# An attention and two-MLP kernel on one core: the second token chunk prepared inside the last head, second-MLP passes of 3, 2, 2, 2, 3 pairs, and engine orders written out

### What is the reference?

```python
def _attn_ref(q, k, v, centroids):          # q, k, v (2, 8, 768, 64), centroids (8, 16, 64)
    scale = 1.0 / np.sqrt(D)
    q_n, k_n, c_n = (x / (np.linalg.norm(x, axis=-1, keepdims=True) + 1e-06) for x in (q, k, centroids))
    q_assign = np.argmax(np.einsum('bhsd,hcd->bhsc', q_n, c_n), axis=-1)
    k_assign = np.argmax(np.einsum('bhsd,hcd->bhsc', k_n, c_n), axis=-1)
    mask = q_assign[:, :, :, None] == k_assign[:, :, None, :]
    scores = np.where(mask, scale * np.matmul(q, k.transpose(0, 1, 3, 2)), -1000000000.0)
    attn = np.exp(scores - np.max(scores, axis=-1, keepdims=True))
    attn = attn / (np.sum(attn, axis=-1, keepdims=True) + 1e-09)
    return np.matmul(attn, v)

def _moe_ref(x, w_in, w_out):               # (1536, 512) x (512, 2048) x (2048, 512)
    h = x @ w_in
    g = np.where(h >= 1, h, np.where(h <= -1, 0.0, (h + 1) ** 2 / 4.0))
    return g @ w_out

def _moe2_ref(x, w_gate, w_val, w_out, rms_g):   # (512, 1536) twice, then (1536, 512)
    rms = np.sqrt(np.mean(x * x, axis=-1, keepdims=True) + 1e-06)
    xn = x / rms * rms_g
    g = xn @ w_gate
    return (g * (1.0 / (1.0 + np.exp(-g))) * (xn @ w_val)) @ w_out
```

### Which lines change?

- `BLOCKS2` makes the passes of the second MLP 3, 2, 2, 2 and 3 pairs instead of 3, 3, 3, 3. The pairs stay 12, and so do the steps (60), the products and the three weight buffers; the order of loads follows. There is one more pass, so one more round of adding the down products to the result.
- The second token chunk is prepared largely within the last head, in parts (`PARTS`): whatever the first 15 heads yield is summed, rounded and split there, the part of the last pair of heads afterwards. The second weight pair is loaded and split one block earlier. The SBUF layout of the attention phase is rearranged so that these tiles do not lie over tiles still in use.
- `down(0)` follows `up(1)` and `down(1)` follows `up(2)`; before, both followed `up(1)`.
- Between the MLPs the sum of squares is taken on TensorE after `down(s)` and into bank B, the waits of `up` for the norm's banks stand before single sub-products and no longer at its head, ScalarE copies the sums out before the square root, and the adding of squares moves from GpSimd to VectorE.
- The orders of ScalarE, VectorE and GpSimd for steps 0 to 6 and 19 to 32 (GpSimd: for all) are written out operation by operation.

```diff
--- before.py
+++ after.py
@@ -80,9 +80,9 @@
         C0 = region(3072)
         A0 = region(0)
         U10 = region(2 * WE * 4)
+        T10 = region(2 * TE * 4)
+        G0 = region(2 * 2 * 2 * CH * 4)
         S0 = region(21 * HC * 4)
-        G0 = region(2 * 2 * 2 * CH * 4)
-        T10 = region(2 * TE * 4)
         T20 = region(2 * TE * 4)
         U20 = region(2 * WE * 4)
         assert at[0] <= nc.sbuf_usable_end
...
@@ -167,10 +162,15 @@
         tpair = attention("tpair", [P, S], F32, HB)
         rsb = attention("rsb", [P, S], F32, HB)
         cb = attention("cb", [P, NH, 4 * NC], F32R, NH * 4 * NC * 4)
+        osb = [attention(f"osb{i}", [P, S], F32, HB) for i in range(2)]
+        eqb = attention("eqb", [P, 2 * NT, NC], F32, 768)
+        eqr = attention("eqr", [P, 2 * NT, NC], F32, 768)
         assert aat[0] <= nc.sbuf_usable_end
-        osb = [place(f"osb{i}", [P, S], F32, O10, i * HB) for i in range(2)]
-        eqb = place("eqb", [P, 2 * NT, NC], F32, O10, 2 * HB)
-        eqr = place("eqr", [P, 2 * NT, NC], F32, O10, 2 * HB + 768)
+        vnat = place("vnat", [P, 2, NT, D], F32, O10)
+        stage = place("stage", [2 * NC, S], F32R, O10, HB)
...
@@ -369,8 +373,9 @@
         block = ctx.enter_context(nc.Block())
         ATT = NH // 2
 
+        BLOCKS2 = (0, 3, 5, 7, 9, 12)
         GROUPS = [(0, [2 * b, 2 * b + 1]) for b in range(NP1 // 2)] + \
-                 [(1, [NP1 + 3 * b + i for i in range(3)]) for b in range(NP2 // 3)]
+                 [(1, [NP1 + i for i in range(a, b)]) for a, b in zip(BLOCKS2, BLOCKS2[1:])]
         STEPS = [(mlp, c, pairs, q) for mlp, pairs in GROUPS for c in range(NCH) for q in pairs]
         NS = len(STEPS)
         NG = NCH * len(GROUPS)
@@ -381,15 +386,8 @@
         GATES = NP1 * NCH
         BANK_A, BANK_B, BANK_C, BANK_D = (bank(i) for i in (0, 1, 4, 5))
         Y = (2, 3, 6, 7)
-        SQUARES_AT = (21, 23, 25)
-        SUMS_AT = (22, 25, 27)
-        NORM_AT = (23, 26, 28)
-        SPREAD_AT = (23, 27, 30)
-        SPLIT_AT = {(22, 0): (3, 0, 2), (22, 1): (3, 2, 1), (23, 0): (3, 3, 2), (23, 1): (3, 5, 2),
-                    (24, 0): (4, 0, 2), (24, 1): (4, 2, 1), (25, 1): (4, 3, 2), (26, 0): (4, 5, 2),
-                    (27, 0): (5, 0, 2), (27, 1): (5, 2, 1), (28, 0): (5, 3, 2), (29, 0): (5, 5, 2)}
-        HIGH_AT = {(22, 0): (3, 0, 3), (23, 0): (3, 3, 4), (24, 0): (4, 0, 3), (25, 1): (4, 3, 2), (26, 0): (4, 5, 2),
-                   (27, 0): (5, 0, 3), (28, 0): (5, 3, 2), (29, 0): (5, 5, 2)}
+        NORM_AT = (22, 25, 27)
+        SPREAD_AT = (23, 26, 28)
         J_ORDER = (0, 4, 6, 1, 2, 3, 5)
...
@@ -421,6 +419,13 @@
             return {0: part(c, 0, 0), 4: part(c, 1, 0), 6: part(c, 1, 1)}.get(j, traw[c][:, j])
 
         T_SUM = {1: 1, 2: 2, 3: 3, 5: 4}
+        TURN = {0: 0, 2: 1, 3: 2, 4: 3, 5: 4}
+        PARTS = ((0, None), (4, None), (2, None), (6, 0), (1, 0), (3, 0), (5, 0), (1, 1), (3, 1), (5, 1), (6, 1))
+        PART_AT = {j: max(i for i, (k, _) in enumerate(PARTS) if k == j) for j in range(PROD)}
+        PART_SUM = {(2, None): 1, (1, 0): 2, (3, 0): 3, (5, 0): 4, (1, 1): 5, (3, 1): 6, (5, 1): 7}
+
+        def some(ap, r):
+            return ap if r is None else ap[:, r]
 
...
@@ -471,9 +476,14 @@
                 sp.dma_start(o2raw[f % NO2][:, :], w_out2[f * P:(f + 1) * P, :]).then_inc(out_loaded[f % NO2], 16)
 
             def blk(n, u, fixed, pair):
+                if fixed == NH - 2:
+                    sp.wait_ge(qk_transposed, NH)
+                    sp.wait_ge(assignment_products, NH)
+                    sp.wait_ge(qk_assembled[1], filled(NH - 1, 1, DMAS))
+                    load_up(1)
                 if fixed == NH - 1:
-                    sp.wait_ge(scores_done, NT * NH)
-                    load_up(1)
+                    sp.wait_ge(v_split, NH)
+                    load_out1(1)
                 if on(fixed, "msk"):
                     h, s = n + 2, u
                     apart(sp)
@@ -506,23 +516,42 @@
 
             blocks(sp, blk)
             sp.wait_ge(attention_written, 2 * ATT)
-            load_out1(1)
             load_up(2)
-            for q in range(2, NP1, 2):
-                load_up(q + 1)
-                load_out1(q)
-                load_out1(q + 1)
-                load_up(q + 2)
-            load_up(NP1 + 1)
-            load_up(NP1 + 2)
-            for q in range(NP1, NP1 + 6):
-                load_out2(q)
-            for q in range(NP1 + 3, NP1 + NP2, 3):
-                for i in range(3):
-                    load_up(q + i)
-                if q + 3 < NP1 + NP2:
-                    for i in range(3):
-                        load_out2(q + 3 + i)
+            load_up(3)
+            load_out1(2)
+            load_out1(3)
+            load_up(4)
+            load_up(5)
+            load_out1(4)
+            load_out1(5)
+            load_up(6)
+            load_up(7)
+            load_out1(6)
+            load_out1(7)
+            load_up(8)
+            load_up(9)
+            load_up(10)
+            load_out2(8)
+            load_out2(12)
+            load_out2(9)
+            load_out2(10)
+            load_out2(11)
+            load_out2(13)
+            load_up(11)
+            load_up(12)
+            load_up(13)
+            load_out2(14)
+            load_up(14)
+            load_out2(15)
+            load_out2(16)
+            load_up(15)
+            load_up(16)
+            load_out2(17)
+            load_out2(18)
+            load_out2(19)
+            load_up(17)
+            load_up(18)
+            load_up(19)
             for c in range(NCH):
                 for m in range(TPC):
                     i = c * TPC + m
@@ -686,12 +715,6 @@
                     pe.wait_ge(reciprocals_copied, ATT)
                 else:
                     pe.wait_ge(corner_copied, s)
-                for i, at in enumerate(NORM_AT):
-                    if s == at + 1:
-                        pe.wait_ge(rms_taken, i + 1)
-                for i, at in enumerate(SPREAD_AT):
-                    if s == at + 1:
-                        pe.wait_ge(inverse_copied, i + 1)
                 if c == 0:
                     pe.wait_ge(up_split, PIECES * (q + 1))
                 prep = 3 * mlp + c
@@ -700,10 +723,18 @@
                                                    (BANK_A, False), (BANK_C, False), (BANK_D, False))):
                     if fresh and prep == 0:
                         pe.wait_ge(first_t_low, J_AT[j] + 1)
+                    elif fresh and prep == 1:
+                        pe.wait_ge(second_low, PART_AT[j] + 1)
                     elif fresh:
-                        pe.wait_ge(t_low, PROD * (prep - 1) + J_AT[j] + 1)
+                        pe.wait_ge(t_low, PROD * (TURN[prep] - 1) + J_AT[j] + 1)
                     if s and j in (1, 2):
                         pe.wait_ge(combined, 6 * (s - 1) + 4 + j)
+                    if j == 2 and s - 1 in SPREAD_AT:
+                        pe.wait_ge(inverse_copied, 2 * SPREAD_AT.index(s - 1) + 1)
+                    elif j == 3 and s - 1 in SPREAD_AT:
+                        pe.wait_ge(inverse_copied, 2 * SPREAD_AT.index(s - 1) + 2)
+                    elif j == 3 and s - 1 in NORM_AT:
+                        pe.wait_ge(sums_taken, NORM_AT.index(s - 1) + 1)
                     if j == 4:
                         pe.wait_ge(snapped, s + 1)
                     elif j > 4:
@@ -750,36 +781,32 @@
 
             def sum_squares(c, s):
                 pe.wait_ge(sums_low, c + 1)
-                pe.wait_ge(corner_copied, s + 1)
+                pe.wait_ge(combined, 6 * s + 4)
                 for m in range(TPC):
                     for i, x in enumerate((sumh, suml)):
-                        last = pe.matmul(BANK_A[:, HC + 2 * m:HC + 2 * m + 2], x[:, m * P:(m + 1) * P], ones[:, 0:2],
+                        last = pe.matmul(BANK_B[:, HC + 2 * m:HC + 2 * m + 2], x[:, m * P:(m + 1) * P], ones[:, 0:2],
                                          start=(i == 0), stop=(i == 1))
                 last.then_inc(squares_summed, 1)
 
             def spread_inverse(c, s):
                 pe.wait_ge(rms_inverse, c + 1)
-                pe.wait_ge(corner_copied, s + 1)
-                pe.wait_ge(combined, 6 * s + 4)
+                pe.wait_ge(combined, 6 * s + 6)
                 for m in range(TPC):
-                    last = pe.transpose(bank(m // 2)[:, HC + m % 2 * P:HC + (m % 2 + 1) * P],
+                    dst = (BANK_D, BANK_B)[m // 2]
+                    last = pe.transpose(dst[:, HC + m % 2 * P:HC + (m % 2 + 1) * P],
                                         zt[c][:, m:m + 1].to_broadcast([P, P]), ident[:, :])
-                last.then_inc(inverse_spread, 1)
+                    if m % 2:
+                        last.then_inc(inverse_spread, 1)
 
             for s in range(NS + 1):
                 if s < NS:
                     up(s)
+                if s > 0:
+                    down(s - 1)
```

(512 more changed lines are left out.)

357 lines of the change are left out of this document (232 added, 125 removed).

### Where does the old version spend its time?

One profiled execution on the slowest core, in us unless ns is written; L12 is line 12 of the kernel. 1 busy time (PEld: TensorE's weight loads), 2 busy tenths in 40 slices (PEclk: granted clock), 3 DMA queues, 4 the chain that ended last, 5 costly groups with the idle time before them and its releaser, 6 DMA issues. The chain is left out here.

```text
span 881.5 us, 15255 instructions
## 1 busy us (share of the span) xinstructions
PE 819.9 (93%) x5341; PEld 745.3 (85%) x5341; DVE 638.8 (72%) x1195; ACT 495.5 (56%) x885; POOL 409.4 (46%) x362
## 2 busy tenths in 40 slices
PE   4899999999999869999999998888998998999898
PEld 4788888888887769998998987777988997999897
DVE  4799889889887676576566668786665676678565
ACT  3788888778887655655655667655432222222221
POOL 0134523326556671463354439884195079039100
PEclk9999999999999989999999998899999999999999
DMA  6766465475331100100200200110020030010002
GB/s 139 180 165 135 100 152 129 95 158 124 83 71 43 58 0 25 66 7 25 72 1 25 72 1 25 48 49 0 26 84 1 1 95 14 2 48 25 25 36 84
DMA packets 65506, 54.92 MB, mean 62 GB/s; under 512 B 30112, under 2 KB 52640, under 8 KB 65440
## 3 DMA queue, kind: packets, MB, share of 16 engines
q1 hardware_dynamic: 65440, 54.06, 24.6%
HBM read 27.30 MB, written 3.15 MB: 35 GB/s over the span
## 5 line engine op out<-in xcount | busy, mean ns | idle before, releaser
L713 PE MATMUL ps<-th,wh 128*128 128x256 f32 x840 | 244.6, 291 | 30.1 <-ACT snap L897 11.8
L713 PE MATMUL ps<-tl,wh 128*128 128x256 f32 x840 | 242.3, 289 | 0.0
L713 PE MATMUL ps<-th,wl 128*128 128x256 f32 x840 | 242.3, 288 | 0.0
L713 PEld LDWEIGHTS ps<-th,wh 128*128 128x128 f32 x840 | 165.5, 197 | 37.4 <-issue 15.4
L713 PEld LDWEIGHTS ps<-tl,wh 128*128 128x128 f32 x840 | 165.9, 197 | 2.0
L713 PEld LDWEIGHTS ps<-th,wl 128*128 128x128 f32 x840 | 165.7, 197 | 0.0
L1079 DVE TENSOR_SCALAR_CACHE_REDUCE sf<-ps 128x768 f32<-128x768 f32 x96 | 91.2, 951 | 27.2 <-PE ps L559 26.2
L1353 POOL TENSOR_TENSOR wl<-wraw,wh 128x448 fp32r<-128x448 f32 x80 | 103.7, 1326 | 1.5
L806 ACT ACTIVATE pth<-ps 128x512 fp32r<-128x512 f32 x144 | 84.4, 589 | 30.3 <-PE ps L583 18.2
L816 ACT ACTIVATE pbuf<-sf,minn 128x768 f32<-128x768 f32 x96 | 89.7, 934 | 19.8 <-DVE sf L1079 19.6
L1334 POOL TENSOR_TENSOR wraw<-corner,wraw 128x256 f32<-128x256 f32 x20 | 17.9, 896 | 175.6 <-DMA wraw<-in_moe_w_val 106.8
(11 more groups left out here) (130 smaller groups left out, 1784.7 us busy)
## 6 DMA issues: line engine op xcount, KB each, us to landing
q<-atile SPq DMA_DIRECT2D x32, 192.0 KB, 3.3
k<-atile SPq DMA_DIRECT2D x32, 192.0 KB, 3.6
o1raw<-in_moe_w_out SPq DMA_DIRECT2D x8, 512.0 KB, 3.8
nat<-in_q SPq DMA_DIRECT2D x16, 192.0 KB, 3.8
nat<-in_k SPq DMA_DIRECT2D x16, 192.0 KB, 4.0
q<-btile SPq DMA_DIRECT2D x16, 192.0 KB, 3.2
k<-btile SPq DMA_DIRECT2D x16, 192.0 KB, 4.0
vnat<-in_v SPq DMA_DIRECT2D x16, 192.0 KB, 3.6
```

What stands on the lines that cost most here:

```text
L713: last = pe.matmul(dst[:, 0:HC], a[w][:, j, kt, :], b[c][:, j, kt, :], start=(opened and kt == 0 and i == 0), stop=(kt == KH - 1 and i == ...
```

### How long did it take before?

| | |
|---|---|
| Median of 3 runs | 884.11 us (880.26 to 885.94) |
| Profiled execution, its own time | 883.33 us |
| Its span | 881.5 us |
| Busy PE / DVE / ACT / POOL | 819.9 / 638.8 / 495.5 / 409.4 us |
| Mean granted TensorE clock | 0.977 |

### What was predicted before the run?

The prediction took TensorE to bound the kernel through both MLPs; gains of 12 + 17 + 8 less 2 us gave 35 us, so 884 becomes 849 us, between 838 and 865.

### Did it help?

Faster: a run takes 4.1% less time than it did.

The changed kernel takes 847.61 us (median of 4 runs, 845.96 to 848.38) against 884.84 us before on the same chip: a ratio of 0.9591, with a 95% interval of 0.9561 to 0.9622.

The account below looks back on a forecast made before the run.

Parts of the forecast that it names:

- a cost: More GpSimd and ScalarE work inside the last two heads, plus one more VectorE round reading out down banks: 2 us.
- the turns of passes: Second MLP: three turns lose about 14.5 us to late GpSimd weight splitting and half-clock restarts; 12 us expected back.
- between the MLPs: From 349.10 to 617.09 us, 27 us lost; 17 expected back, as sums, norm and preparation still chain and GpSimd is nearly full.
- the start of the first MLP: A 6.0 us wait plus half-clock stretch cost about 10.5 us before 338.60, a few more ahead; 8 us expected back.
- The basis: Both MLPs: TensorE bounds, undisturbed steps take 10.50 us (first) and 7.78 (second); only time beyond these can be won.
- What was to make the kernel slower: Long written orders and two-pair passes add waits and clock drops, some 4 us at a dozen places: near 895 us; slower 0.03.

### Why was the prediction right, and which of its terms was not?

The forecast was 849 us from 884, made of three gains and a cost: 12 us at the turns of passes, 17 us between the MLPs, 8 us at the start of the first MLP, less 2 us. The kernel takes 847.6 us. The traces give 15.2, 10.0 and, with the cost taken off, 11.2 us. The three places were forecast rightly, and so was the mechanism at the turns and at the start; between the MLPs the limit was another than forecast. That the total fell within 1.4 us was in part luck, since a gain sized 7 us too large was made up by two sized too small. The main cause of the gain is that TensorE no longer stands still or runs at half clock where its input came late, most of all at the turns of passes in the second MLP (where one pass ends and the next begins): the new pass sizes alone took the kernel before from 883.0 to 868.3 us.

**The basis held.** TensorE sets the time through both MLPs and its work did not change: a step of the second MLP still takes 7.78 us, one of the first 10.50. The time came from idle and half-clock stretches: TensorE idled 21.4 us less, its busy time fell by 15.0 us with the same number of instructions while its mean granted clock went from 0.977 to 0.998, and the attention phase gave nothing (the first up product starts at 285.2 before and 285.7 after).

**The turns of passes: 15.2 us against 12 forecast; the largest single part.** With three pairs per pass and three weight buffers the low parts of the third weight pair came late from GpSimd at every turn: TensorE waited 9.9 us in four waits, the longest 3.1, and often ran on at half clock behind them. With passes of 3, 2, 2, 2, 3 no such wait is left. Put into the kernel before by itself, the pass sizes took it from 883.0 to 868.3 us; taken out of the changed kernel, they cost 11.8 us by the medians (12.8 us from step 29 to the end) and brought the waits back (0.9, 2.6, 3.1 and 3.1 us). The forecast expected 12 back of the 14.5 us lost there; practically all of it came, as no such wait remained and the added round of emptying banks on VectorE did not delay TensorE.

**The start of the first MLP: 11.2 us net against 8, less 2 for work inside the heads.** Two things carry it. With the second chunk prepared after the last head and all other orders kept, TensorE waited 4.7 us for its low parts and 2.9 us for sums queued behind them; step 5 (counted from 0) came 7.1 us later and the kernel took 853.9 us, 6.3 more. The rest matches what order alone is worth: in the kernel before, ScalarE had two emptied banks and three conversions standing ahead of the snapshot, its copy of a bank that TensorE waits for. Moving that snapshot and two sums of VectorE forward in the kernel before, and nothing else, cut the 6.0 us wait to 2.1, brought step 5 4.3 us forward, and took 3.6 us off the median (ratio 0.9956, interval 0.9939 to 0.9972), although in the profiled execution the lead was gone again by step 29. Preparing the second chunk inside the last head made TensorE start the first MLP later: at 285.7, 286.5 and 287.5 us in three profiles of kernels that do so, and at 285.2 to 285.3 in four that do not. So this cost 0.4 to 2.3 us, and the forecast had put 2 us for all costs together.

**Between the MLPs: 10.0 us against 17. This term was mis-sized, and for a reason the forecast did not name.** It was forecast that sums, norm and preparation would form a chain and GpSimd would be nearly full. GpSimd was nearly full, but the engine that held TensorE up was VectorE, slowed by GpSimd. Up to step 24 the change won 9.3 us: before, TensorE stood for 3.1 us in step 23, waiting for a sum of VectorE, and 2.9 us at the head of step 24, where all waits for the norm stood, and ran much of that stretch at half clock (granted clock 0.66 from 547 to 560 us); now the longest wait there is 0.8 us. From step 24 to step 29 it won 0.7: 53.3 us where five undisturbed steps (four of 7.78 us, and one of 10.50 because a down product of the first MLP falls into it) need 41.6. These are the stretches of the changed kernel there (busy time of each engine in 10 us):

```profile
540.00:550.00 10.00, 8.02 (x45) 7.38 (x44) 10.00 (x12) 6.14 (x12) 8.63 (x8) 0.83 0.23 79
550.00:560.00 10.00, 8.85 (x52) 7.53 (x51) 10.00 (x10) 4.56 (x8) 9.92 (x8) 1.00 0.04 3
560.00:570.00 10.00, 7.21 (x48) 6.33 (x47) 9.90 (x15) 2.25 (x5) 10.00 (x9) 1.00 0.20 77
570.00:580.00 10.00, 10.00 (x75) 9.46 (x74) 6.70 (x15) 9.27 (x18) 0.55 (x1) 1.00 0.01 2
```

The columns are TensorE, its weight loads, VectorE, ScalarE, GpSimd, the clock, and DMA. For 30 us VectorE (third) has hardly a gap and GpSimd (fifth) few, while TensorE idles 5.9 us of them; when GpSimd rests, from 570 us, VectorE does 15 operations in 6.7 us instead of 10 to 15 in 10, and TensorE is full. VectorE is not only full of work: it is slowed. Its 128x512 operations with both operands in SBUF take 1.1 to 1.8 us from 536 to 570 us, beside a busy GpSimd, and 0.68 us while it rests; sums with an operand in PSUM take 0.41 us (256 columns) or 0.68 us (512) throughout. The Trainium skill, page "SBUF — State Buffer", section "SBUF: two separate sides", has the rule: VectorE and GpSimd share one pair of SBUF ports as an exclusive lock, and a VectorE operation with two SBUF inputs is held up by a GpSimd operation that reads SBUF. The trace agrees: in the MLPs of the changed kernel 72 such operations took over 1.0 us, and every one of them ended 0.53 to 0.55 us after a GpSimd operation that had been running beside it, as if its own work began only then. With part of GpSimd's work left out between the MLPs, so that it was busy 19.2 instead of 32.5 of 34 us (the low parts of the weights of pairs 9 and 10 and of the output weights of pairs 8 to 13, TensorE's work unchanged in number and shape), many of these operations fell to 0.68 us, VectorE was busy 36.9 instead of 47.4 us in steps 24 to 29, these steps took 45.3 instead of 53.0 us, and the kernel took 840.4 us in its one run. Two other kernels with the changed kernel's orders there needed 49.6 and 49.9 us for the same steps, so 4 to 8 us are held by VectorE waiting for GpSimd. That is the larger part, and perhaps all, of the 7 us that were forecast there and did not come.

**What was to make the kernel slower did not occur.** The forecast had the long written orders and the two-pair passes make new waits at a dozen places. The new waits are few and short: the longest of the whole MLP part is 2.0 us, against 6.0 before.

What stays open: whether moving the adding of squares from GpSimd to VectorE helped or hurt was not tried by itself, nor the down products that now alternate with the up products at the start. No run shows how much of the 9.3 us ahead of step 24 belongs to the moved waits and how much to the written-out orders.

### What carries over to other kernels?

Where one engine prepares blocks for another in rotating buffers, count from the freeing of a buffer to its next use: with three buffers, a pass of two blocks leaves one ready ahead and hid a turn that a pass of three could not (14.7 us here, for one more round of reading out results that never made TensorE wait). An engine that executes its list strictly in order should have the operation that the bottleneck waits for ahead of everything merely useful; read that from the releaser of the longest wait. When VectorE is the limit, look at what GpSimd does at the same moment before moving work between the two: VectorE's operations with two operands in SBUF wait for GpSimd's here, and with VectorE's work left alone, thinning GpSimd's gave 4 to 8 us of a stretch of 50 to 53.

### What did the runs show of the hardware that was not expected?

- A VectorE sum or difference of 128x512 with two SBUF operands took 0.68 us alone, mostly 1.1 to 1.8 us beside a busy GpSimd, and up to 2.2 us in single cases; with a PSUM operand there was no difference (0.41 us for 256 columns). The slowed ones all ended 0.53 to 0.55 us after a GpSimd operation ended.
- Waits of the same length did not always cost the same behind them: at the first turn of passes, 2.61 us of idle time were followed by an up product at full clock (granted 1.00) in the changed kernel with the old passes, and 2.62 us by one partly at half clock (0.79) in the kernel before with the snapshot moved.
- The stretch between the MLPs, with the same orders on every engine, took 3 us more or less from one run's profile to another's: from step 24 to step 29 the changed kernel needed 53.0 us, with the old passes 49.9 us, with the second chunk after the last head 49.6 us.
